# A three-stage kernel: the MLP of the second stage regrouped from eight groups of 288 tokens to five of up to 512

## The diff under test

The MLP goes over all 2304 tokens in five groups, four of 512 and one of 256, that cross the batches; all loops are written out. The split inputs x_hi and x_lo have one buffer instead of two and are split by feature block and batch piece; the square is written to a buffer of its own by VectorE, while ScalarE computes the high part itself with its Square function. Rows leave in 18 blocks of 128 tokens instead of 20 (five for each batch, the fifth of 64). In a row block, one multiplication for each of the four feature blocks has identity and gates side by side as its moving operand; the four logit parts are added by VectorE. The last row block uses the banks of the hidden sums. The token numbers are made in the MLP stage, and the routing works on 18 columns instead of 20.

```diff
-COLS = B * QC
+COLS = TOK // P
...
+                token=sb("token", [P, COLS], F32),
+                y_row=[sb(f"y_row{p}", [P, DM + 8 * E], F32) for p in range(2)])
...
-EARLY = HALF // P
+GROUP_T = 512
+GROUPS = [(lo, min(GROUP_T, TOK - lo)) for lo in range(0, TOK, GROUP_T)]
+NG = len(GROUPS)
+BLK = TOK // P
+PART = P + 2 * E
+SEG = TAIL
+def token_rows(rows, j):
+    b, jj = divmod(j, S // SEG)
+    if jj < 2 * LAST:
+        lo = b * S + (jj % 2) * SEG * LAST
+        return rows[lo:lo + SEG * LAST, :].rearrange("(p c) d -> p c d", c=LAST)[:, jj // 2, :]
+    return rows[b * S + MAIN:(b + 1) * S, :]
...
-        x_hi = [sb(f"x_hi{p}", [P, KC, HALF], F32R) for p in range(2)]
-        x_lo = [sb(f"x_lo{p}", [P, KC, HALF], F32R) for p in range(2)]
-        r_buf = [sb(f"r_buf{p}", [P, HALF], F32) for p in range(2)]
-        g_hi = [sb(f"g_hi{p}", [P, HALF], F32R) for p in range(2)]
-        g_lo = [sb(f"g_lo{p}", [P, HALF], F32R) for p in range(2)]
-        y_T = sb("y_T", [P, KC * S], F32)
-        raw_ring = y_T[:, 0:4 * DM].rearrange("p (n d) -> p n d", n=4)
-        y_T4 = y_T[:].rearrange("p (c s) -> p c s", c=KC)
+        x_hi = sb("x_hi", [P, KC, GROUP_T], F32R)
+        x_lo = sb("x_lo", [P, KC, GROUP_T], F32R)
+        r_buf = sb("r_buf", [P, GROUP_T], F32)
+        g_buf = sb("g_buf", [P, GROUP_T], F32)
+        g_hi = [sb(f"g_hi{p}", [P, GROUP_T], F32R) for p in range(2)]
+        g_lo = [sb(f"g_lo{p}", [P, GROUP_T], F32R) for p in range(2)]
+        y_T = sb("y_T", [P, KC, GROUP_T], F32)
         y_row = con["y_row"]
-        gates = sb("gates", [P, KC, 2 * E], F32)
-        zero_row = sb("zero_row", [1, DM], F32)
-        h_ps = [psum(f"h_ps{p}", [P, 512]) for p in range(2)]
+        marks = sb("marks", [P, KC // 2, P + 4 * E], F32)
+        h_ps = psum("h_ps", [P, 2, 512])
         y_ps = [psum(f"y_ps{d}", [P, 512]) for d in range(KC)]
-        row_ps = psum("row_ps", [P, 512])
-        logit_ps = psum("logit_ps", [P, 512])
+        row_ps = psum("row_ps", [P, 2, 512])
...
+            for a in range(2):
+                lo = a * (P + 2 * E)
+                for k, w in enumerate((w_gate, w_output_gate)):
+                    sp.dma_start(marks[:, :, lo + k * E:lo + (k + 1) * E],
+                                 w.rearrange("(j a p) e -> a p j e", a=2, p=P)[a]).then_inc(gates_in, 16)
+            sp.wait_ge(zero_set, 1)
+            sp.dma_start(y_rows[DUMMY:DUMMY + 1, :], r_buf[0:1, :]).then_inc(zero_out, 16)
...
+            for m in range(BLK):
+                sp.wait_ge(row_copied, m + 1)
+                for u in range(2):
+                    rows = slice(u * SEG, (u + 1) * SEG)
+                    sp.dma_start(token_rows(y_rows, 2 * m + u).rearrange("p (j x) -> p j x", j=2),
+                                 y_row[m % 2][rows].rearrange("p (j x) -> p j x", j=2)[:, :, 2 * E:2 * E + 2 * P]
+                                 ).then_inc(row_out[m % 2], 16)
...
+            def rows_and_logits(q, m):
+                if m == 0:
+                    pe.wait_ge(gates_in, 64)
+                    pe.wait_ge(ident_copied, 2)
+                pe.wait_ge(yt_act, 2 * (q + 1))
+                pe.wait_ge(yt_dve, 2 * (q + 1))
+                if m >= 1 and m < BLK - 1:
+                    pe.wait_ge(row_copied, m)
+                if m == BLK - 1:
+                    pe.wait_ge(relu_done, NG * FC)
+                c0 = m * P - GROUPS[q][0]
                 for d in range(KC):
-                    pe.transpose(row_ps[0:rows, d * P:(d + 1) * P], y_T4[:, d, c * P:c * P + rows], ident[:])
-                for d in range(KC):
-                    last = pe.matmul(logit_ps[0:rows, c * 2 * E:(c + 1) * 2 * E], y_T4[:, d, c * P:c * P + rows],
-                                     gates[:, d, :], start=(d == 0), stop=(d == KC - 1))
+                    j, a = divmod(d, 2)
+                    last = pe.matmul(row_bank(m)[:, j, a * PART:(a + 1) * PART], y_T[:, d, c0:c0 + P],
+                                     marks[:, j, a * 2 * E:a * 2 * E + PART], start=True, stop=True)
                 last.then_inc(row_set, 1)
-            def batch(b, prev):
-                for f2 in range(2 * FC):
-                    n = 2 * FC * b + f2
-                    hidden_group(b, f2)
-                    if f2 > 0 or prev:
-                        output_group(b, f2 - 1)
-                    if prev and EARLY <= f2 < QC:
-                        rows_and_logits(b - 1, f2)
-                    if FC + 2 <= f2 < FC + 2 + EARLY:
-                        rows_and_logits(b, f2 - FC - 2)
-            def hidden_group(b, f2):
-                n, q = 2 * FC * b + f2, 2 * b + f2 // FC
-                if f2 % FC == 0:
-                    pe.wait_ge(xh_done, q + 1)
-                    pe.wait_ge(xl_done, q + 1)
-                if not static(n) or n >= 2:
+            def hidden_group(q, f):
+                n, cols = FC * q + f, width(q)
+                if n >= 2:
                     pe.wait_ge(relu_done, n - 1)
-                f, hf = f2 % FC, f2 // FC
                 for kc in range(KC):
+                    if f == 0:
+                        pe.wait_ge(xh_done, split_before(q, kc + 1))
+                        pe.wait_ge(xl_done, split_before(q, kc + 1))
                     hi, lo = (w[:, kc, f * P:(f + 1) * P] for w in (w_in_hi, w_in_lo))
                     for m, (w, x) in enumerate(((hi, x_hi), (hi, x_lo), (lo, x_hi))):
-                        last = pe.matmul(h_ps[f % 2][:, 0:HALF], w, x[hf][:, kc, :],
+                        last = pe.matmul(h_ps[:, f % 2, 0:cols], w, x[:, kc, 0:cols],
                                          start=(kc == 0 and m == 0), stop=(kc == KC - 1 and m == 2))
                 last.then_inc(h_done, 1)
-            def output_group(b, f2):
-                n, f = 2 * FC * b + f2, f2 % FC
+            def output_group(q, f):
+                n, cols = FC * q + f, width(q)
                 pe.wait_ge(g_done, n + 1)
-                q = 2 * b + f2 // FC
-                if f == 0 and not (static(q) and q == 0):
+                if f == 0 and q >= 1:
                     pe.wait_ge(yt_act, 2 * q)
                     pe.wait_ge(yt_dve, 2 * q)
-                if static(q) and q == 0:
+                if q == 0:
                     pe.wait_ge(w_hi_done, f + 1)
                     pe.wait_ge(w_lo_done, f + 1)
                 for d in range(KC):
                     hi, lo = (w[:, f, d * P:(d + 1) * P] for w in (w_out_hi, w_out_lo))
                     for m, (w, g) in enumerate(((hi, g_hi), (hi, g_lo), (lo, g_hi))):
-                        last = pe.matmul(y_ps[d][:, 0:HALF], w, g[f % 2][:],
+                        last = pe.matmul(y_ps[d][:, 0:cols], w, g[f % 2][:, 0:cols],
                                          start=(f == 0 and m == 0), stop=(f == FC - 1 and m == 2))
                 last.then_inc(y_step, 1)
-            batch(0, False)
-            with pe.Fori(1, B) as b:
-                batch(b, True)
-            output_group(B, -1)
-            for c in range(EARLY, QC):
-                rows_and_logits(B - 1, c)
+            for q in range(NG):
+                for f in range(FC):
+                    hidden_group(q, f)
+                    if f >= 1:
+                        output_group(q, f - 1)
+                    if q >= 1 and f >= 2 and f % 2 == 0 and f // 2 <= len(blocks(q - 1)):
+                        rows_and_logits(q - 1, blocks(q - 1)[f // 2 - 1])
+                output_group(q, FC - 1)
+            for m in blocks(NG - 1):
+                rows_and_logits(NG - 1, m)
...
         @block.scalar
         def _(act):
+            def split_x(q):
+                if q >= 1:
+                    act.wait_ge(h_done, FC * q)
+                for kc in range(KC):
+                    for b, s, n, off in pieces(q):
+                        nc.scalar.activation(x_hi[:, kc, off:off + n], x_T[:, b * KC + kc, s:s + n],
+                                             ACT.Copy).then_inc(xh_done, 1)
             def split_w(f):
                 act.wait_ge(w_raw_in[f % 4], 16 * (f // 4 + 1))
+                nc.scalar.activation(w_out_hi[:, f, :], y_T[:, f % 4, :], ACT.Copy).then_inc(w_hi_done, 1)
+            def relu_and_high(q, f):
+                n, cols = FC * q + f, width(q)
+                act.wait_ge(h_done, n + 1)
+                if n == 0:
+                    act.wait_ge(zero_out, 16)
+                else:
+                    act.wait_ge(sq_done, n)
+                    act.wait_ge(g_hi_done, n)
+                nc.scalar.activation(r_buf[:, 0:cols], h_ps[:, f % 2, 0:cols], ACT.Relu).then_inc(relu_done, 1)
+                act.wait_ge(relu_done, n + 1)
+                if n >= 2:
+                    act.wait_ge(y_step, n - 1)
+                nc.scalar.activation(g_hi[f % 2][:, 0:cols], r_buf[:, 0:cols], ACT.Square).then_inc(g_hi_done, 1)
+            def copy_y(q):
+                act.wait_ge(y_step, FC * (q + 1))
+                if q == 0:
```

(152 more changed lines are left out.)

101 lines of the change are left out of this document (12 added, 89 removed).

## The program it belongs to

```python
def _attn_ref(q, k, v, tau):          # 4 x 8 x 576 x 64
    scores = scale * np.matmul(q, k.transpose(0, 1, 3, 2))
    thresh = np.max(scores, axis=-1, keepdims=True) - tau
    ...
    return np.matmul(attn, v).astype(np.float32)

def _moe_ref(x, w_in, w_out):         # 2304 x 512, 512 x 2048, 2048 x 512
    h = x @ w_in
    r = np.maximum(h, 0.0)
    g = r * r
    return (g @ w_out).astype(np.float32)

def _moe2_ref(x, w_gate, w_output_gate, w1, w2):   # 8 experts, 512 x 1024 x 512
    logits = x @ w_gate
    e_idx = np.argmax(logits, axis=1)
    ...
    eom = 1.0 / (1.0 + np.exp(-(x @ w_output_gate)))
    for e in range(E):
        mask = e_idx == e
        h = np.maximum(x[mask] @ w1[e], 0.0)
        ye = h @ w2[e]
        out[mask] = gate_w[mask, None] * eom[mask, e, None] * ye
```

## The kernel as it stood

| what | before |
|---|---|
| time, median of three runs | 1112.62 us |
| the profiled execution, its time | 1115.11 us |
| its span in the trace | 1113.4 us |
| TensorE multiplications busy (PE) | 1042.4 us, 94% |
| VectorE busy (DVE) | 664.1 us, 60% |
| ScalarE busy (ACT) | 554.3 us, 50% |
| mean granted clock of TensorE | 0.975 |
| first hidden to last output multiplication of the MLP | 335.69 to 778.67 us |
| 345 to 783 us: VectorE idle ahead of the square, ended by the ReLU | 241.7 us |
| 345 to 783 us: ScalarE idle ahead of the ReLU, ended by TensorE | 341.9 us |
| 460 to 500 us: PE busy, clock | 40.00 us, 1.00 |
| 500 to 700 us: PE busy, clock | 193.51 us, 0.98 |
| 700 to 780 us: PE busy, clock | 78.72 us, 1.00 |
| 780 to 790 us: PE busy, clock | 4.17 us, 0.72 |

### Its profile

One profiled execution on the slowest core, in us unless ns is written; L12 is line 12 of the kernel. 1 busy time (PEld: TensorE's weight loads), 2 busy tenths in 40 slices (PEclk: granted clock), 3 DMA queues, 4 the chain that ended last, 5 costly groups with the idle time before them and its releaser, 6 DMA issues. The chain is left out here.

```text
span 1113.4 us, 22407 instructions
## 1 busy us (share of the span) xinstructions
PE 1042.4 (94%) x8153; PEld 924.9 (83%) x8153; DVE 664.1 (60%) x1336; ACT 554.3 (50%) x854; POOL 432.9 (39%) x689
## 2 busy tenths in 40 slices
PE   7999999999989999999899989999379999999995
PEld 5778787787869999999899989999367777777774
DVE  5888787877855534343334333433567777777773
ACT  4777777777762311111111111111167888777772
POOL 4777777777750000000000000000147766667752
PEclk9999999999998999999999999999579999999998
DMA  4323223232203100000000000000782455511100
GB/s 107 80 60 82 53 66 80 63 81 51 53 2 115 39 20 1 25 1 20 3 25 1 20 2 24 1 20 1 277 322 112 166 197 183 190 38 39 39 28 22
DMA packets 76314, 75.40 MB, mean 68 GB/s; under 512 B 48815, under 2 KB 54959, under 8 KB 76210
## 3 DMA queue, kind: packets, MB, share of 16 engines
q1 hardware_dynamic: 72690, 63.49, 18.5%
q0 software_dynamic: 3520, 10.49, 2.8%
HBM read 64.52 MB, written 10.49 MB: 67 GB/s over the span
## 5 line engine op out<-in xcount | busy, mean ns | idle before, releaser
L820 ACT ACTIVATE r_buf<-h_ps 128x288 f32<-128x288 f32 x128 | 52.7, 412 | 348.2 <-PE h_ps L777 348.2
L884 DVE TENSOR_TENSOR r_buf<-r_buf 128x288 f32<-128x288 f32 x128 | 58.7, 459 | 244.4 <-ACT r_buf L820 244.4
L1156 POOL MEMSET ones<- 128x128 bf16 x1 | 0.2, 210 | 454.0 <-POOLq L637 454.0
L1322 ACT ACTIVATE w_hi<-w_experts 128x2048 fp32r x88 | 161.5, 1908 | 14.0 <-issue 14.0
L1093 DVE TENSOR_TENSOR w_lo<-w_experts,w_hi 128x2048 fp32r<-128x2048 f32 x66 | 149.5, 2292 | 28.0 <-ACT w_hi L1322 28.0
L777 PE MATMUL h_ps<-x_hi,w_in_hi 128*128 128x288 f32 x512 | 154.5, 302 | 6.6 <-DVE x_lo L878 3.5
L777 PE MATMUL h_ps<-x_hi,w_in_lo 128*128 128x288 f32 x512 | 151.9, 297 | 3.4 <-issue 3.4
L777 PE MATMUL h_ps<-x_lo,w_in_hi 128*128 128x288 f32 x512 | 152.5, 298 | 0.0
L796 PE MATMUL y_ps<-g_hi,w_out_hi 128*128 128x288 f32 x512 | 151.5, 296 | 0.3 <-DVE g_lo L890 0.3
L796 PE MATMUL y_ps<-g_hi,w_out_lo 128*128 128x288 f32 x512 | 151.3, 296 | 0.0
L796 PE MATMUL y_ps<-g_lo,w_out_hi 128*128 128x288 f32 x512 | 151.2, 295 | 0.0
(11 more groups left out here) (193 smaller groups left out, 2338.6 us busy)
## 6 DMA issues: line engine op xcount, KB each, us to landing
w_experts<-in_moe_w_dram SPq DMA_DIRECT2D x16, 2048.0 KB, 12.6
k_raw<-in_k_dram SPq DMA_DIRECT2D x32, 128.0 KB, 3.1
q_raw<-in_q_dram SPq DMA_DIRECT2D x32, 128.0 KB, 2.9
w_raw<-in_moe_w_in_dram SPq DMA_DIRECT2D x16, 256.0 KB, 3.2
v_nat<-in_v_dram SPq DMA_DIRECT2D x16, 256.0 KB, 2.6
y_T<-in_moe_w_out_dram SPq DMA_DIRECT2D x16, 256.0 KB, 2.7
y_rows<-y_row SPq DMA_DIRECT2D x16, 256.0 KB, 2.2
v_odd<-in_v_dram SPq DMA_DIRECT2D x16, 64.0 KB, 2.3
```

Of the source, the lines that this page charges most:

```text
L820: nc.scalar.activation(r_buf[f % 2][:], h_ps[f % 2][:, 0:HALF], ACT.Relu).then_inc(relu_done, 1)
L884: nc.vector.tensor_tensor(r[:], r[:], r[:], ALU.mult).then_inc(g_ops, 1)
L1156: nc.gpsimd.memset(ones[:], 1.0).then_inc(pool_set, 1)
L1322: nc.scalar.activation(group_of(w_hi, g), raw_group(buf, g), ACT.Copy).then_inc(hi_done, 1)
```

## A guess before measuring

TensorE was taken to bound the stage where the change acts, running almost without idle time from 335.69 to 778.67 us. The terms summed to 34 us, of which 33 were kept: 1080 us predicted, range 1073 to 1091.

## Timing with the edit

The edit saved 3.1% of the run time.

The changed kernel takes 1078.77 us (median of four runs, 1078.22 to 1079.23); the kernel before, beside it, 1112.75 us. The ratio is 0.9686, 95% interval 0.9656 to 0.9716: 34.0 us less, where 33 were forecast.

A forecast was written before the change was run, and what follows sets the result against it.

The forecast's parts named there:

- Wider groups: MLP multiplications on TensorE: 1536 x 0.2275 + 384 x 0.120 = 395.5 us against 409.5, minus 14; only the fixed part shrinks.
- The loops: TensorE's loop in the MLP, written out: its "issue" waits go, minus 6.5 us, and about 2 more for the clock.
- Row blocks: Transposes and gate records merged: a block goes from 1.45 to about 1.05 us, 17 blocks become 16, minus 7 us.
- The end: Last multiplication to copied logits: two blocks on two banks, after shorter copies, need about 4.3 us instead of 7, minus 2.7.
- The start: The first input split comes in pieces: minus 1.2 us.
- Routing: Routing works on 18 columns instead of 20: minus 1 us.
- Moving work between VectorE and ScalarE is worth nothing.: Stage where the change acts: both engines wait for TensorE (241.7 and 341.9 us), so shifting work between them gains nothing.
- The new costs: x_hi and x_lo have one buffer, but TensorE still has 5.4 us of output work; first piece ready after some 3.
- the way to 1118 us: Merged products at four times the gate distance, 5 us stall per group change, loop waits returning; slower given chance 0.03.

## Review

### Why the prediction was right

Predicted were 1080 us, from a sum of 34 us; measured were 1078.77 and 34.0 less. The main cause is that TensorE, which sets the length of the MLP, issues fewer multiplications for the same columns, 1920 instead of 3072, and loses no time at loop turns: the stream, from the first hidden to the last output multiplication, took 442.98 us and takes 412.27. Of these 30.7 us, 13.2 are the wider groups, 9.7 the loops, 6.4 the row blocks and 1.3 the start.

- **Wider groups, 14 us forecast.** Each multiplication costs its columns and about 13 ns. The mean distances at full clock are 0.1329 us at 288 columns, 0.2271 at 512 and 0.1200 at 256, so 408.0 us became 394.8: 13.2 less. Run with other widths, the kernel lies on the same line: at 384 columns 0.1735 us apart and 1085.3 us in all, at 256 columns, with the wait for the zero row taken away, 1102.3 us. Right, and the largest term.
- **The loops, 6.5 us of idle time and 2 of clock.** The distances at TensorE's two loop turns were 7.3 us too long and those behind the second, at the lower clock, 2.3. With the loops alone written out in the old kernel it took 1103.5 us instead of 1114.2, and its stream was 9.1 us shorter. Right.
- **Row blocks (finished tokens turned back into rows, with their gate products), 7 us.** 17 blocks of together 22.3 us in the stream became 16 of 15.8. Both prices were set too high, 1.45 us a block before and 1.05 after where the stream shows 1.34 and 0.99, which hardly changes the difference. With transposes and gate products apart again the new kernel took 1084.2 us, 5.4 more. Right.
- **The end, 2.7 us.** From the last multiplication to the last logits 7.21 us became 4.07. Only a part of that is the second pair of banks: with one pair the last logits come 1.07 us later and the experts' first load 0.7. The rest is the third block that fell away and the shorter copies, which no run takes apart.
- **The start, 1.2 us.** The first hidden multiplication came 1.2 us sooner. Not forecast: the first 21 multiplications had run at the lower clock, 2.1 us lost, and in the new kernel's profile they do not. Against that stands a new wait at the first output block, 0.8 us with the step behind it, for the first ReLU waits until the zero row is stored; net 1.3 us in the stream.
- **Routing, 1 us.** From the first weight load to the first gather there are 17.96 us instead of 19.67, but to the first expert product 26.89 instead of 27.43: of 1.7 us saved, 1.2 went back into the wait for the gathered rows, a step that the forecast did not have. That half a us was left is a miss of half the term. From the weight load to the end the profile shows 2.4 us less, but that is not shown to be an effect of the change: the stretch took 323.4 to 325.7 us in four profiles with the old routing and 322.6 to 325.5 in eight with the new.
- **"Moving work between VectorE and ScalarE is worth nothing."** Near enough. With the high part on VectorE again the new kernel took 1080.7 us, 1.9 more, which is at the edge of what the medians resolve; 0.9 of it are waits of TensorE for the low part.
- **The new costs.** Single input buffers cost no stall at a group change: TensorE's waits in the MLP are 2.3, 0.9 and 0.5 us, at its two ends, and the distances around the changes between groups of 512 are the usual ones. Nor did the way to 1118 us come about: merged products at four times the price, 5 us of stall at every group change and loop waits that return. A merged block took 0.99 us, and no wait for "issue" is left.

That the total met the forecast to a microsecond is partly luck. In the stream 29.5 us were forecast (14, 8.5 and 7) and 29.3 measured for the same three terms, 13.2, 9.7 and 6.4: errors of 0.8, 1.2 and 0.6 us cancel. The 1.3 us at the start were not foreseen, and are not certain either: in two of six variants of the changed kernel with an equal idle time of 2.1 to 2.3 us ahead, the clock fell there all the same. And the profiled pair is 36.7 us apart where the medians are 34.0, because the profiled execution of before, 1115.1 us, was 2.4 above its median; the shares above are those of this pair.

What stays open is why the clock falls where it does. The same start, with TensorE idle 1.9 us ahead of it, ran at full clock in one kernel and at half in another.

### What to carry to other kernels

When TensorE is busy without a gap, count its instructions: each costs a fixed part beside its columns (about 13 ns here), so make each as wide as the buffers allow, and look for the small operations between the large ones, such as a row block's transposes and gate products, that share a stationary operand and can be one multiplication. Price each part at the stage where it acts, in distances between starts, and add the idle time that the trace calls "issue" around loop turns; here those three gave 29 of the stream's 31 us. With narrow groups also look at the distances around the group changes: at 256 columns they cost 4 us that no list of waits shows. Behind every long idle time of TensorE look at the granted clock of what follows; where the idle time can't go, a few unread multiplications in it were worth 2 to 4 us.

### What the runs showed of the hardware

- A turn of TensorE's loop cost two idle times, 1.29 and 1.69 us at the first turn and 1.79 and 1.73 at the second, with eight multiplications between them, though the body was 768 multiplications long. Written out, none of it came back: no "issue" wait appears in 412 us of straight code. Why a turn takes so long was not tested.
- At the stream's start the clock fell (to 0.5, 1.2 GHz) in all three profiles with TensorE idle for 3.5 or 4.2 us ahead, in two of seven with 2.1 or 2.3 us, and in three of four with 1.9 us; the multiplications then ran at it for 3.4 to 5.9 us, and in the kernel with groups of 256 twice for 3.4. After the same loop turns it fell once in one profile and twice in another. With the loops written out it was 1.00 from 346 us to the stream's end in every profile.
- Unread multiplications raised the clock in the routing to 1.00 from 767 us on, where it had been 0.50 until 784, while the weights were being loaded at 365 to 392 GB/s beside them.
- The gather of the first rows took longer, from its issue to the first transposes, the busier the DMA was beside it: 5.2 us in the kernel before at a DMA share of 0.85, 6.4 in the changed kernel at 1.05, which has its gather nearer to the weight load. So 1.7 us won ahead of the gather gave 0.5 behind it.
